# Logits spread between products, weights ahead of operands, and four sums moved to GpSimd

### What does this kernel compute?

```python
def reference(...):
    attn = chunked_attention(q, k, v)          # 4 x 8 heads x 576 tokens x 64, chunks of 64
    x = attn.transpose(0, 2, 1, 3).reshape(2304, 512)
    h = x @ w_in                               # 512 -> 2048
    x = (h - np.tanh(h)) @ w_out               # 2048 -> 512
    logits = x @ w_gate                        # 512 -> 8
    P = np.exp(logits - logits.max())
    for _ in range(8):
        P /= P.sum(1, keepdims=True) + 1e-09
        P /= P.sum(0, keepdims=True) + 1e-09
        P *= N / E
    out = 0
    for e in range(8):
        out += P[:, e:e+1] * (np.maximum(x @ w1[e], 0.0) @ w2[e])   # 512 -> 1024 -> 512
```

### What was edited?

It reorders work within the engines' programs. Logits go to TensorE in six parts, each between two products. The order of the operands becomes B11, B21, B22, T1, T2, T3, T4, and the last pair's ring slots start with 2 and 3. Around the first expert the weights' parts come ahead of the operands' parts, and the maximum and the exponential come later. The rounds of the router stand ahead of the splits of weights in `outputs`. The last four sums (`last_t1` to `last_t4`) are GpSimd's and no longer VectorE's. In the first network one part of a down product moves ahead of p4.

```diff
-        RING1, RING2 = (0, 1, 0, 1, 0, 1, 0), (0, 1, 2, 3, 0, 1, 0)
+        RING1, RING2 = (0, 1, 0, 1, 0, 1, 0), (2, 3, 0, 1, 0, 1, 0)
-        SET_ORDER = (B11, B21, T1, B22, T2, T3, T4)
+        SET_ORDER = (B11, B21, B22, T1, T2, T3, T4)
-        UP_LOADS = (4, 13)
+        UP_LOADS = (4, 15)
...
+            def last_t1():
+                first, second = (two_of(PAIR_OF[Y2], 0, half) for half in range(2))
+                pool.wait_ge(gate_ready, PAIRS)
+                pool.wait_ge(set_lo, 7 * Y2 + SET_ORDER.index(B11) + 1)
+                pool.tensor_tensor(first, second, first, ALU.subtract).then_inc(set_add, 1)
...
             make_consts()
-            for n in range(2, QUADS):
-                mix_up(quad2(0, n))
+            mix_up(quad2(0, 2))
+            last_t1()
+            mix_up(quad2(0, 3))
+            last_t2()
+            last_t3()
+            last_t4()
...
+            quad(0, 0, after=lambda: up_plain_hi(quad2(0, 2), 2))
             set_his(Y2, range(0, 2))
-            quad(0, 0)
-            up_plain_hi(quad2(0, 2), 2)
-            set_his(Y2, range(2, 4))
             quad(0, 1, after=lambda: up_mixed_hi(quad2(0, 2), 2))
             up_plain_hi(quad2(0, 3), 3)
+            set_his(Y2, range(2, 3))
             quad(0, 2, after=lambda: up_mixed_hi(quad2(0, 3), 3), chunks=False)
-            exp_logits()
-            set_his(Y2, range(4, 6))
+            set_his(Y2, range(3, 5))
...
             quad(0, 3, chunks=False)
-            set_his(Y2, range(6, 7))
             hide12(quad2(0, 3), 3)
+            set_his(Y2, range(5, 7))
             hide22(quad2(0, 3), 3)
+            exp_logits()
+            dn_chunk_hi(0, 4)
+            dn_chunk_hi(0, 5)
             hide21(quad2(0, 3), 3)
...
                 up_plain_lo(u0, 0)
+                y(i, 1, 0)
                 gate21(i, 1)
+                y(i, 1, 1)
                 rest21(i, 1)
-                y(i, 1, 0)
-                y(i, 1, 1)
...
+                before(0)
                 if not last:
                     up_mixed_lo(quad2(i + 1, 0), 0)
-                before(0)
                 add_out(i, e, order, 0)
                 add_out(i, e, order, 1)
+                before(2)
                 if not last:
                     up_plain_lo(quad2(i + 1, 1), 1)
-                before(2)
...
+            quad(0, 0, after=lambda: up_plain_lo(quad2(0, 2), 2))
             set_low(Y2, 0)
             set_low(Y2, 1)
-            quad(0, 0)
+            quad(0, 1, after=lambda: up_mixed_lo(quad2(0, 2), 2))
             copy_gate(2)
             max_over_rows()
-            set_t1(Y2)
-            up_plain_lo(quad2(0, 2), 2)
-            quad(0, 1, after=lambda: (max_over_row(), up_mixed_lo(quad2(0, 2), 2)))
+            up_plain_lo(quad2(0, 3), 3)
             set_low(Y2, 2)
+            quad(0, 2, after=lambda: (max_over_row(), up_mixed_lo(quad2(0, 3), 3)), chunks=False)
             set_low(Y2, 3)
-            up_plain_lo(quad2(0, 3), 3)
-            negate_max()
-            quad(0, 2, after=lambda: up_mixed_lo(quad2(0, 3), 3), chunks=False)
-            set_t2(Y2)
-            set_t3(Y2)
-            set_t4(Y2)
-            set_low(Y2, 4)
+            set_low(Y2, 4)
+            quad(0, 3, chunks=False)
+            low12(quad2(0, 3), 3)
+            negate_max()
             set_low(Y2, 5)
...
                 down_part1(i, 1, 0)
+                down_part1(i, 2, 0)
                 p4(X, u, 1)
-                down_part1(i, 2, 0)
...
-            def logits(pair):
+            def logits(pair, t):
...
-                for t in range(2 * SUB):
-                    for kt in range(KD):
-                        last = nc.tensor.matmul(gate_ps(pair)[:, t * E:(t + 1) * E],
+                for kt in range(KD):
+                    last = nc.tensor.matmul(gate_ps(pair)[:, t * E:(t + 1) * E],
...
                 p4(set_b, u, 3)
+                pe.wait_ge(gate_nmax, 1)
                 down_part(0, 2, (0, 1))
...
+            pe.wait_ge(x0_lo, x0_at(B11, 1) + 1)
+            p1(set_a, 0, 0)
             attend(STEPS - 4)
             turn(STEPS + 1)
-            pe.wait_ge(x0_lo, x0_at(B11, 1) + 1)
-            p1(set_a, 0, 0)
...
-                quad(X, quad1(i, 0), 0)
                 if i in (PARTS + 1, 2 * PARTS + 1):
-                    logits(i // PARTS - 1)
-                second_quad1(X, i)
+                    pair = i // PARTS - 1
+                    quad(X, quad1(i, 0), 0, logits_beside(pair, {1: 0, 2: 1, 5: 2, 6: 3, 3: 4}))
+                    second_quad1(X, i, logits_beside(pair, {1: 5}))
...
-            quad(set_b, quad2(0, 0), 0)
-            logits(2)
-            quad(set_b, quad2(0, 1), 1, after_p6=turn_max)
-            quad(set_b, quad2(0, 2), 2, after_p6=spread_max)
-            quad(set_b, quad2(0, 3), 3)
+            quad(set_b, quad2(0, 0), 0, logits_beside(2, {2: 0, 5: 1, 6: 2, 3: 3}))
+            quad(set_b, quad2(0, 1), 1, logits_beside(2, {1: 4, 2: 5}))
+            quad(set_b, quad2(0, 2), 2, lambda p: turn_max() if p == 6 else None)
+            quad(set_b, quad2(0, 3), 3, lambda p: spread_max() if p == 6 else None)
```

More of the change, by code:

```diff
@@ L391, in x0_add_at @@
             return X0_ADDS.index((o, kt))
-        UP_LOADS = (4, 13)
-        MIX_AT = {6: ((0, 0),), 7: ((0, 1),), 9: ((0, 2),), 10: ((0, 3),), 15: ((1, 0),), 16: ((1, 1),)}
+        UP_LOADS = (4, 15)
+        MIX_AT = {6: ((0, 0),), 7: ((0, 1),), 9: ((0, 2),), 10: ((0, 3),), 16: ((1, 0),), 17: ((1, 1),)}
         TAILS_AT = {1: (1, 0), 2: (1, 1), 5: (2, 0), 6: (2, 1), 8: (3, 0), 9: (3, 1)}
@@ L619, in mix_up, with last_t2, last_t3, last_t4 @@
                     mix(u)
+            def last_t1():
[3 more added lines that the diff above has]
+                pool.tensor_tensor(first, second, first, ALU.subtract).then_inc(set_add, 1)
+            def last_t2():
+                pair = PAIR_OF[Y2]
+                pool.wait_ge(set_add, 4 * Y2 + 1)
+                pool.wait_ge(set_lo, 7 * Y2 + SET_ORDER.index(T1) + 1)
+                pool.tensor_tensor(two_of(pair, 0, 0), two_of(pair, 2, 1), two_of(pair, 0, 0),
+                                   ALU.subtract).then_inc(set_add, 1)
+            def last_t3():
+                pair = PAIR_OF[Y2]
+                pool.wait_ge(set_add, 4 * Y2 + 1)
+                pool.tensor_tensor(two_of(pair, 0, 1), two_of(pair, 2, 1), two_of(pair, 0, 1),
+                                   ALU.subtract).then_inc(set_add, 1)
+            def last_t4():
+                pair = PAIR_OF[Y2]
+                pool.wait_ge(set_add, 4 * Y2 + 2)
+                pool.wait_ge(set_lo, 7 * Y2 + SET_ORDER.index(B21) + 1)
+                pool.tensor_tensor(two_of(pair, 2, 0), two_of(pair, 2, 0), two_of(pair, 0, 0),
+                                   ALU.subtract).then_inc(set_add, 1)
             def make_consts():
@@ L956, in _ @@
             quad(0, 3, chunks=False)
-            set_his(Y2, range(6, 7))
             hide12(quad2(0, 3), 3)
+            set_his(Y2, range(5, 7))
             hide22(quad2(0, 3), 3)
+            exp_logits()
+            dn_chunk_hi(0, 4)
+            dn_chunk_hi(0, 5)
             hide21(quad2(0, 3), 3)
-            for x in range(4, KF):
-                dn_chunk_hi(0, x)
+            dn_chunk_hi(0, 6)
+            dn_chunk_hi(0, 7)
             up_plain_hi(quad2(1, 0), 0)
@@ L1302, in outputs @@
             def outputs(i, e, order, last=False, before=lambda m: None):
+                before(0)
                 if not last:
                     up_mixed_lo(quad2(i + 1, 0), 0)
-                before(0)
                 add_out(i, e, order, 0)
                 add_out(i, e, order, 1)
+                before(2)
                 if not last:
                     up_plain_lo(quad2(i + 1, 1), 1)
-                before(2)
                 add_out(i, e, order, 2)
+                before(3)
                 if not last:
                     up_mixed_lo(quad2(i + 1, 1), 1)
-                before(3)
                 add_out(i, e, order, 3)
+                before(4)
                 if not last:
                     up_plain_lo(quad2(i + 1, 2), 2)
-                before(4)
                 add_out(i, e, order, 4)
+                before(5)
                 if not last:
                     up_mixed_lo(quad2(i + 1, 2), 2)
-                before(5)
                 add_out(i, e, order, 5)
@@ L1454, in scale_ahead @@
                 dve.wait_ge(scaled, max(m, 1) + 1)
+            quad(0, 0, after=lambda: up_plain_lo(quad2(0, 2), 2))
             set_low(Y2, 0)
             set_low(Y2, 1)
-            quad(0, 0)
+            quad(0, 1, after=lambda: up_mixed_lo(quad2(0, 2), 2))
             copy_gate(2)
             max_over_rows()
-            set_t1(Y2)
-            up_plain_lo(quad2(0, 2), 2)
-            quad(0, 1, after=lambda: (max_over_row(), up_mixed_lo(quad2(0, 2), 2)))
+            up_plain_lo(quad2(0, 3), 3)
             set_low(Y2, 2)
```

(78 more changed lines are left out.)

### What did one profiled run look like?

How to read it: one execution, slowest core, us unless ns; L and a number is a source line. 1 busy time by engine, 2 the same in 40 slices (tenths; PEclk the granted TensorE clock), 3 DMA queues, 4 the chain that set the end, 5 groups by cost and what they waited for, 6 DMA issues and landing times.

```text
span 2029.3 us, 31797 instructions
## 1 busy us (share of the span) xinstructions
PE 1978.4 (97%) x11251; PEld 1815.6 (89%) x11251; DVE 1242.6 (61%) x1893; ACT 855.0 (42%) x1545; POOL 633.6 (31%) x829
## 2 busy tenths in 40 slices
PE   7899999999889999999999999999999999999999
PEld 6799999999878999889988889998898988899988
DVE  6887777787666655545565455555456554555553
ACT  5755445454323444333443334443344433344331
POOL 6511211212133333333233333333323333333330
PEclk9999999999899999999999999999999999999999
DMA  9522222233422222112532122222152221222211
GB/s 214 122 63 68 58 63 63 63 100 128 148 63 64 76 73 74 60 58 72 191 94 64 61 62 72 72 72 62 62 200 85 73 62 61 63 72 72 72 60 44
DMA packets 118203, 167.79 MB, mean 83 GB/s; under 512 B 33392, under 2 KB 66672, under 8 KB 118128
## 3 DMA queue, kind: packets, MB, share of 16 engines
q1 hardware_dynamic: 98288, 113.42, 19.1%
q0 software_dynamic: 18240, 52.97, 8.6%
q10 hardware_dynamic: 1600, 0.39, 0.1%
HBM read 151.01 MB, written 15.73 MB: 82 GB/s over the span
## 4 chain that ended last, share of the span: by engine, by line
PE 77%; DVE 8%; issue 4%; ACT 4%; DMA 3%; POOL 2%; SPq 1%; DVEq 0%; POOLq 0%; ACTq 0%
PE ps L1556 12%; PE ps L1558 12%; PE ps L1557 12%; PE ps L1674 12%; PE ps L1675 12%; PE ps L1673 12%; DMA up_raw<-in_moe_w 2%; PE ps L1624 2%; PE ps L1626 1%; PE ps L1625 1%; DVE up_lo L1076 1%; PE ps L1653 1%; DVE up_lo L1081 1%; DVE dn_lo L1086 1%; ACT up_hi L729 1%
## 5 line engine op out<-in xcount | busy, mean ns | idle before, releaser
L1556 PE MATMUL ps<-set_b,up_hi 128*128 128x384 f32 x1456 | 492.4, 338 | 13.3 <-DVE kept L1109 6.0
L1558 PE MATMUL ps<-set_b,up_lo 128*128 128x384 f32 x1456 | 489.9, 336 | 0.0
L1557 PE MATMUL ps<-set_b,up_hi 128*128 128x384 f32 x1456 | 489.8, 336 | 0.0
L588 POOL DMA_DIRECT2D up_raw<-in_moe_w x276 | 200.3, 730 | 450.7 <-DVE up_lo L1081 418.7
L1556 PEld LDWEIGHTS ps<-set_b,up_hi 128*128 128x128 f32 x1456 | 275.8, 189 | 20.8 <-DVE kept L1109 8.0
L1557 PEld LDWEIGHTS ps<-set_b,up_hi 128*128 128x128 f32 x1456 | 275.7, 189 | 3.0
L1558 PEld LDWEIGHTS ps<-set_b,up_lo 128*128 128x128 f32 x1456 | 275.4, 189 | 0.0
L1292 DVE SCALAR_TENSOR_TENSOR acc<-ps,P,acc 128x512 f32<-128x512 f32 x126 | 94.6, 750 | 274.8 <-PE ps L1675 274.8
L725 ACT ACTIVATE up_hi<-up_raw 128x768 fp32r<-128x768 f32 x120 | 101.2, 843 | 377.8 <-DMA up_raw<-in_moe_w 321.0
L607 POOL TENSOR_TENSOR up_raw<-up_raw 128x256 f32<-128x256 f32 x120 | 90.6, 755 | 446.8 <-DVE up_lo L1076 446.5
L1674 PE MATMUL ps<-dn_lo,h_hi 128*128 128x512 f32 x576 | 226.4, 393 | 0.0
(11 more groups left out here) (132 smaller groups left out, 3373.2 us busy)
## 6 DMA issues: line engine op xcount, KB each, us to landing
dn_raw<-in_moe_w SPq DMA_DIRECT2D x192, 256.0 KB, 2.7
up_raw<-in_moe_w POOLq DMA_DIRECT2D x92, 256.0 KB, 3.2
up_raw<-in_moe_w POOLq DMA_DIRECT2D x184, 128.0 KB, 2.9
dn_raw<-in_moe_w_out SPq DMA_DIRECT2D x48, 256.0 KB, 2.7
xs<-ring SPq DMA_DIRECT2D x28, 384.0 KB, 3.3
set_b<-xs SPq DMA_DIRECT2D x12, 768.0 KB, 5.8
up_raw<-in_moe_w_in SPq DMA_DIRECT2D x24, 256.0 KB, 2.8
up_raw<-in_moe_w_in SPq DMA_DIRECT2D x48, 128.0 KB, 2.8
```

The source lines that it names most:

```text
L588: pool.dma_start(up_raw[:, at * 256:at * 256 + width].rearrange("p (k f) -> p k f", f=128), w1_v[ds(e, 1), :, kt, f * 128:(f + 1) * 128].r ...
L1556: nc.tensor.matmul(dst, ah, bh, start=first and kt == 0, stop=False, skip_group_check=True)
L1557: nc.tensor.matmul(dst, ah, bl, start=False, stop=False, skip_group_check=True)
L1558: last = nc.tensor.matmul(dst, al, bh, start=False, stop=kt == 1, skip_group_check=True)
```

### What were the times without the change?

| | before |
|---|---|
| time, median of 3 runs | 2023.26 us (2021.71 to 2024.59) |
| time of the profiled execution | 2030.99 us |
| its span in the profile | 2029.3 us |
| PE busy | 1978.4 us (97%) |
| DVE busy | 1242.6 us (61%) |
| ACT busy | 855.0 us (42%) |
| POOL busy | 633.6 us (31%) |
| mean granted TensorE clock | 0.989 |
| first, second, third block of logits on PE, by the chain | 6.46, 6.50, 8.99 us, from 257.07, 397.07 and 505.61 us |
| DVE, one sum of 768 columns (L1052, L1058, L1064, L1071) | 949 to 951 ns |

### Did it help?

New time over old: 0.996, so close to no change.

The changed kernel takes 2019.17 us (median of 20 executions, 2009.78 to 2024.57) against 2026.65 us for the kernel before in the same comparison (20 executions, 2020.19 to 2033.12). The ratio is 0.996, 95% interval 0.995 to 0.997: about 8 us off, where 22 had been forecast. The profiled execution has a span of 2018.9 us against 2029.3.

What follows compares the result with a forecast made beforehand. The prediction took TensorE, 97% busy, to bound the kernel. Its terms, 11 (clock) + 1 (weight loads) + 4 (down products) + 8 (first expert) - 2 (GpSimd's sums) = 22 us off 2023.3, gave 2001 us, range 1990 to 2013.

Steps and rivals of the forecast that it cites:

- spread as eight short matmuls between products of six long ones, the clock should mostly hold: Three blocks of logits, 48 short matmuls each: 17 us lost to a lowered clock, of which spreading them recovers 11 us.
- the third block before the change: Third block of logits, 505 to 546 us: clock 0.75, counted as 10.3 us of the 17 us lost.
- The further 1 us: Logits spread between products: weight loads that now hide under a product, 1 us gained.
- The first network's down products: They wait 3.9 us for VectorE's sums into acc; adding before gating and more work ahead of p4 gain 4 us.
- The first expert's waits: TensorE waits 5.6 us for router's sums, 5.2 for kept22, 2.9 for kept11; 8 of these 13.7 us go.
- GpSimd's sums: Ahead of the fourth quad: about 2.3 us per 768-column sum, ScalarE waits for the second; a cost of 1 to 2 us.
- The other side: Short matmuls lower the clock in every gap, about 30 us at half clock, ScalarE's wait stops TensorE: near 2030 us; slower 0.03.

### Why was the prediction right in its direction and wrong in its size?

The forecast was a gain of 22 us, to 2001 us with a range of 1990 to 2013. The gain was 8 us (ratio 0.996, interval 0.995 to 0.997), and the time, 2019.17 us, lies outside the range.

**The main cause.** The step that failed is "spread as eight short matmuls between products of six long ones, the clock should mostly hold", worth 11 us. It held for the first two sets of logits: 1.00 throughout, and the turn of the first network that holds a set went from 40.9 to 36.9 us, of which 0.8 came off the turns without logits too. That is 3.2 us for each set. It did not hold for the third. The change puts that set's first part two products after the end of the first network, where VectorE has not finished the sums that the logits read. TensorE stands idle for 1.33 us, short matmuls follow, and the granted clock goes to 0.50, TensorE's lower level of 1.2 GHz, and stays there for all six parts and 5.5 us more, from 487.5 to 511.3 us; the 23 us from the end of the first network have 0.60. The same parts at the same places, in a tile order whose first part doesn't have to wait and with another PSUM bank, ran at 1.00 and took 2007.69 us, 0.9899 of before (0.9883 to 0.9915): 12 us less than the changed kernel, by one wait. With that wait put back into the new order and bank the kernel took 2019.59 us (0.9969), though its profiled execution, the shortest of ten, kept its clock at 1.00. So the wait ahead of the parts is the main cause: it makes the fall likely, and the parts between the products then keep the clock down. That the fall itself needs short matmuls isn't shown. With the wait ahead of long products the profiled execution stayed at 1.00 until the logits came; but in the changed kernel the clock fell behind later waits of 1.87 and 2.26 us ahead of long products too, for 6.7 and 3.4 us.

The forecast also put too much down to the third block before the change. It took 10.3 us from the clock of 0.75 over the whole of 505 to 546 us. Split in two, that stretch reads:

```profile
505.00:522.00 17.00, 17.00 (x80) 17.00 (x79) 6.71 (x12) 5.13 (x10) 1.59 (x3) 0.60 0.36 124
522.00:546.00 24.00, 18.90 (x91) 17.50 (x89) 18.22 (x27) 10.03 (x19) 6.97 (x9) 0.86 0.46 155
```

17 x (1 - 0.60) = 6.8 us belong to the block, and 24 x (1 - 0.86) = 3.4 us to a second fall, from 534 to 541 us, behind waits of 1.30 and 2.15 us in the first expert, which spreading the logits can't take away. At the third set the fall so cost 6.8 us before the change and about 12 after it (half of 23.8): 5 us lost where a gain was counted. The further 1 us, for weight loads that hide under a product, doesn't show either. A part between two products takes 0.90 us (1.94 us from one part to the next, less 1.04 for a product), six of them 5.4 us; a block's 6.5 us at a clock of 0.80 are 5.2 us at full clock, by estimate.

The Trainium skill, page "TensorE: Matmul & The Clock Gate", section "Part 1: The HAM clock gate", says that a hardware monitor of TensorE's recent activity sets its clock, and to one of two levels only, half or full. The traces here agree: the stretches wholly at one level show 0.50 or 1.00, and long matmuls follow one another at 0.32 or 0.17 us.

**The first network's down products.** The forecast read 3.9 us of waits for VectorE's sums into acc and counted 4. That left out part of the waits before the change, which the same list shows in a second line:

```profile
PE ps L1624 <- DVE acc L1153: 1.5, 3, 0.5
```

With a last one of 0.5 us behind 480 us there are twelve, one in each turn, 5.9 us in all. So the step was under-sized: a plain turn went from 32.3 to 31.5 us, and the first network as a whole ended 14.2 us earlier, of which the two sets of logits are 6.4 and this about 8. A wait of 0.5 us cost 0.75 us by the turn, where the forecast priced it at its own length; the first matmul after such a pause takes longer as well (0.44 us and not 0.33). With this part of the change alone the kernel before took 0.9975 of its time (0.9961 to 0.999), so the whole-kernel worth lies between 2 and 8 us.

**The first expert's waits.** The forecast took 8 us off 13.7 us of TensorE's waits. The 5.6 us for the router's sums did go, as said. But the waits for VectorE's sums out of PSUM (kept22) went only from 5.2 to 4.9 us, and those for ScalarE's copies out of it (kept11) from 2.9 to 3.6. All waits from 480 to 640 us fell only from 16.3 to 14.4 us. Two reasons are read from the trace, and the second is argued and not shown: GpSimd's sums (next point), and the order of rounds ahead of splits, which brings the second expert's weights later. ScalarE splits them late (580.85 us) and copies kept11 only then, and TensorE waits 0.79, 2.02, 0.94 and 1.01 us in the second expert's first quads, where before it waited twice, 0.83 and 1.01. No run changed this last one alone.

**GpSimd's sums.** The forecast charged 1 to 2 us, by 2.3 us for each sum, and held that TensorE has four products in hand before it needs ScalarE. Two sums took less, 1.82 us, and the last 2.53, but they cost more. A product takes 1.04 us at full clock and not about 2, so the four products in hand were about 4 us of work, and ScalarE waited 4.19 us for the second sum. And the step left out that VectorE slows beside the sums: its split of 384 columns took 2.16 us instead of 0.55. With the four sums back on VectorE the kernel took 2016.17 us, 0.9941 (0.9927 to 0.9955), about 4 us less than the changed kernel, with intervals that overlap a little; 2.4 us of it are TensorE's waits there.

**The other side.** The forecast named short matmuls that pull the clock down in every gap, together with ScalarE's wait for GpSimd, and put the time near 2030 us. ScalarE's wait came. Half clock came for one set of three, and not by the short matmuls alone: at the same places, without the wait ahead of them, they left the clock at 1.00.

### What carries over to other kernels?

Where short matmuls stand between long ones, look at what stands ahead of the first: it must not wait. Here 1.3 us of waiting ahead of six such groups cost 12 us, and starting with tiles whose inputs were done earlier took it away. A wait of about 2 us ahead of long matmuls can bring the clock down too, but it came back within 7 us. Look at the granted clock of the stretch as well as at the waits, since a matmul at half clock counts as busy. Before moving element work from VectorE to GpSimd, look for VectorE work with a deadline that will run beside it: here it took up to four times as long.

### What did the runs show of the hardware?

- The same alternation, eight short matmuls and six long ones, kept whichever clock it began with: 1.00 through both earlier sets, 0.50 through the third, for 23.8 us in which TensorE did not stand idle. Two falls of the same execution with long products behind the wait ended after 6.7 and 3.4 us.
- The same kernel has the fall in some executions and not in others. With the wait it came, by the mean clock (0.989 to 0.992 against 0.995 to 0.997), in 19 of 20 executions of the changed kernel and in 9 of 10 with the new order; without it in none of 4.
- Two VectorE instructions that ran beside GpSimd's sums ended 0.8 and 0.4 us after a GpSimd sum had ended: the split of 768 columns at 534.35 (sum before it to 533.54), the one of 384 columns at 536.44 (sum to 536.03). They look like instructions that stood still until GpSimd's was over and then took about their usual time, 0.95 and 0.55 us. The Trainium skill, page "SBUF — State Buffer", section "SBUF: two separate sides", says that a VectorE instruction with two SBUF inputs and a GpSimd instruction that reads SBUF exclude each other for a whole instruction. By that rule both splits have to wait for the sum, and the trace agrees, with 1.62 and 2.16 us for them. GpSimd's last sum, which began while the first of the splits was under way, took 2.53 us instead of 1.82.
